# Routing the two tiles of a batch pair together instead of one after the other

### What does this kernel compute?

```python
x = attn_out.transpose(0, 2, 1, 3).reshape(B, S, H * D)     # B, S, H * D = 2, 768, 512
logits = einsum('bsd,de->bse', x, w_gate)                    # E = 8
local_gate = sigmoid(einsum('bsd,de->bse', x, w_local))
for b in range(B):
    prev_e = -1
    for s in range(S):
        fresh_e = argmax(logits[b, s])
        e = fresh_e if s == 0 or local_gate[b, s] < 0.5 else prev_e
        prev_e = e
        p = softmax(logits[b, s])
        out[b, s] = p[e] * (relu(x[b, s] @ w1[e]) @ w2[e])
# then: y = (sigmoid(causal_conv5(out)) * (out @ w_val)) @ w_out
```

### What was edited?

The routing is done once for a pair of tiles. One transpose takes the picks of both tiles, with batch 1 on partitions of its own; one hold copy and two scans run over both batches at once; two small copies carry the last rank of one batch over to the other; one route product gives 2 x 10 columns. In the loop VectorE does place and choose in even steps and run_experts in odd ones, and TensorE does route in even and transpose in odd steps, right behind the row products. The first scatters come one step later each, and the last step of the loop has two. GpSimd computes four halves of the first expert's low weights in place of five, and VectorE the fifth. After the loop the transpose of the last pair stands behind early_rows and the late rows of tile 8. Buffers that are not shown change shape to match.

```diff
+ROWS = 3 * Q + E
+BOTH = Q + E
...
-        route_rhs = sb("route_rhs", [Q + E, E + 2], F32R)
+        route_rhs = sb("route_rhs", [ROWS, B, E + 2], F32R)
+        fold = sb("fold", [BOTH, E])
...
-        hold = sb("hold", [E, 2, P])
-        member_rank = sb("member_rank", [Q + E, 2, P], F32R)
-        member = member_rank[0:E]
+        hold = sb("hold", [BOTH, P])
+        member_rank = sb("member_rank", [ROWS, 2, P], F32R)
+        member = member_rank[0:BOTH]
         member_f = member.bitcast(F32)
-        rank_own = member_rank[Q:Q + E]
+        rank_own = member_rank[2 * Q:ROWS]
+        other_count = sb("other_count", [BOTH, 2])
...
-        def ps_late_route(t):
-
-            at = (t - TILES + LATE) // 2 * (E + 2)
-            return (ps_xT if t % 2 else ps_route)[:, at:at + E + 2]
+        def ps_routed(p):
+
+            routed = ps_xT if p == TILES // 2 - 1 else ps_route
+            return routed[:, 0:B * (E + 2)].rearrange("p (t n) -> p t n", t=B)
...
-                pool.wait_ge(slot_ok, min(t + 1, TILES - LATE) if t < TILES - LATE else TILES)
+                pool.wait_ge(slot_ok, t // B * B + B if t < TILES - LATE else TILES)
...
             for t in range(TILES - 1):
                 scale_qk(t + 1, (t + 1) % RING, (t + 1) % 2)
-                half = t - SPLIT_FROM - 1
-                if t == 4:
-                    scatter(0)
                 if t >= 4:
+                    scatter(t - 4)
+                if t == TILES - 2:
                     scatter(t - 3)
-                if t == TILES - 2:
                     low_late(TILES - 4)
                     low_late(TILES - 3)
-                if half >= 0:
+                half = {6: 0, 8: 1, 9: 2, 10: 3}.get(t)
+                if half is not None:
                     split_lo_half(half // 2, half % 2)
...
+            for b in range(B):
+                own = slice(b * Q, b * Q + E)
+                nc.vector.tensor_copy(route_rhs[own, b, 0:E], ident[own, own])
+                nc.vector.tensor_copy(route_rhs[own, b, E:E + 1], iota_col[:, :])
+                nc.vector.memset(route_rhs[2 * Q + b * Q:2 * Q + b * Q + E, b, E:E + 2].bitcast(F32), 1.0)
+                nc.vector.tensor_copy(fold[own, :], ident[own, own])
...
-            def choose(t):
-
-                q = t % 2
-                dve.wait_ge(logit_ok, t + 1)
-                nc.vector.max(top_v[:, q, :], logit[:, t, 0:E])
-                link(nc.vector.tensor_scalar(fresh[:, q, :], logit[:, t, E:E + 1], fresh_below[:, 0:1], None, ALU.is_lt))
-                if t == B - 1:
+            def choose(p):
+
+                t = B * p
+                dve.wait_ge(logit_ok, t + B)
+                for b in range(B):
+                    nc.vector.max(top_v[:, b, :], logit[:, t + b, 0:E])
+                link(nc.vector.tensor_scalar(fresh[:, :], logit[:, t:t + B, E], fresh_below[:, 0:1], None, ALU.is_lt))
+                if p == 0:
                     nc.vector.memset(fresh_below[0:1, :], FRESH_BELOW)
-                link(nc.vector.max_index(top_i[:, q, :], top_v[:, q, :], logit[:, t, 0:E]))
-                link(nc.vector.tensor_copy(top_f[:, q, :], top_i[:, q, 0:1]))
-                if t >= 2:
-                    dve.wait_ge(pickT_ok, t - 1)
-                nc.vector.tensor_scalar(pick[:, q, 0:E], iota8_ps, top_f[:, q, :], fresh[:, q, :],
-                                        ALU.is_equal, ALU.mult)
-                nc.vector.tensor_scalar(pick[:, q, Q:Q + E], ones8_ps, fresh[:, q, :], None,
-                                        ALU.is_gt).then_inc(pick_ok, 1)
-
-            def run_experts(t):
-
-                q = t % 2
-                dve.wait_ge(pickT_ok, t + 1)
-                if t >= 2:
-                    dve.wait_ge(route_ok, t - 1)
-                link(nc.vector.tensor_copy(hold[:, q, :], ps_pick[Q:Q + E, 0:P]))
-                link(nc.vector.tensor_tensor_scan(member[:, q, :], hold[:, q, :], ps_pick[0:E, 0:P],
-                                                  member_f[:, q, P - 1:P] if t >= B else 0.0, ALU.mult, ALU.add))
+                nc.vector.max_index(top_i[:, 0, :], top_v[:, 0, :], logit[:, t, 0:E])
+                link(nc.vector.max_index(top_i[:, 1, :], top_v[:, 1, :], logit[:, t + 1, 0:E]))
+                link(nc.vector.tensor_copy(top_f[:, :], top_i[:, :, 0]))
+                if p:
+                    dve.wait_ge(pickT_ok, p)
+                for b in range(B):
+                    nc.vector.tensor_scalar(pick[:, b, 0:E], iota8_ps, top_f[:, b:b + 1], fresh[:, b:b + 1],
+                                            ALU.is_equal, ALU.mult)
+                nc.vector.tensor_scalar(pick[:, B:2 * B, 0:E], fresh[:, :].unsqueeze(2).broadcast_to([P, B, E]), 0.0, None,
+                                        ALU.is_equal).then_inc(pick_ok, 1)
+
+            def run_experts(p):
+
+                q = p % 2
+                dve.wait_ge(pickT_ok, p + 1)
+                if p >= 2:
+                    dve.wait_ge(route_ok, p - 1)
+                link(nc.vector.tensor_copy(hold[:, :], ps_pick[2 * Q:ROWS, 0:P]))
+                link(nc.vector.tensor_tensor_scan(member[:, q, :], hold[:, :], ps_pick[0:BOTH, 0:P],
+                                                  member_f[:, 1 - q, P - 1:P] if p else 0.0, ALU.mult, ALU.add))
                 link(nc.vector.tensor_tensor_scan(rank[:, q, :], ones_ps, member_f[:, q, :],
-                                                  rank[:, 1 - q, P - 1:P] if t else 0.0, ALU.mult, ALU.add))
-                nc.vector.tensor_tensor(rank_own[:, q, :], rank[:, q, :], member_f[:, q, :], ALU.mult).then_inc(rank_ok, 1)
-
-            def place(t):
-
-                q = t % 2
-                dve.wait_ge(route_ok, t + 1)
-                link(nc.vector.tensor_scalar(far[:, q, :], ps_route[:, E + 1:E + 2], float(CAP), FAR, ALU.is_gt, ALU.mult))
-                nc.vector.tensor_copy(route_tok[:, t, :], ps_route[:, 0:E + 2])
-                link(nc.vector.tensor_scalar(slot_f[:, t:t + 1], ps_route[:, E:E + 1], far[:, q, :], None, ALU.add))
-                nc.vector.tensor_copy(slot_u[:, t:t + 1], slot_f[:, t:t + 1]).then_inc(slot_ok, 1)
-
-            def place_late():
-
-                at = TILES - LATE
-                for q, routed in enumerate((ps_route, ps_xT)):
-                    both = routed[:, 0:2 * (E + 2)].rearrange("p (t n) -> p t n", t=2)
-                    tiles = slice(at + q, TILES, 2)
-                    link(nc.vector.tensor_scalar(late_far[:, q, :], both[:, :, E + 1], float(CAP), FAR, ALU.is_gt, ALU.mult))
-                    nc.vector.tensor_copy(route_tok[:, tiles, :], both)
-                    link(nc.vector.tensor_tensor(slot_f[:, tiles], both[:, :, E], late_far[:, q, :], ALU.add))
-                    nc.vector.tensor_copy(slot_u[:, tiles], slot_f[:, tiles]).then_inc(slot_ok, 2)
+                                                  rank[:, 1 - q, P - 1:P] if p else 0.0, ALU.mult, ALU.add))
+                link(nc.vector.tensor_copy(other_count[Q:BOTH, q:q + 1], rank[0:E, q, P - 1:P]))
+                nc.vector.scalar_tensor_tensor(rank_own[:, q, :], rank[:, q, :], other_count[:, q:q + 1], member_f[:, q, :],
+                                               ALU.add, ALU.mult).then_inc(rank_ok, 1)
+                link(nc.vector.tensor_copy(other_count[0:E, 1 - q:2 - q], rank[Q:BOTH, q, P - 1:P]))
+
+            def place(p):
+
+                dve.wait_ge(route_ok, p + 1)
+                tiles = slice(B * p, B * p + B)
+                link(nc.vector.tensor_scalar(far[:, tiles], ps_routed(p)[:, :, E + 1], float(CAP), FAR, ALU.is_gt, ALU.mult))
+                nc.vector.tensor_copy(route_tok[:, tiles, :], ps_routed(p))
+                link(nc.vector.tensor_tensor(slot_f[:, tiles], ps_routed(p)[:, :, E], far[:, tiles], ALU.add))
+                nc.vector.tensor_copy(slot_u[:, tiles], slot_f[:, tiles]).then_inc(slot_ok, B)
...
-                dve.wait_ge(route_ok, t + 1)
-                nc.vector.tensor_scalar(slot_hots[t - (TILES - LATE)], slot_iota[:, :], ps_late_route(t)[:, E:E + 1], None,
+                dve.wait_ge(route_ok, t // B + 1)
+                nc.vector.tensor_scalar(slot_hots[t - (TILES - LATE)], slot_iota[:, :], ps_routed(t // B)[:, t % B, E:E + 1], None,
...
-                if 3 <= t < TILES - LATE + 3:
-                    place(t - 3)
-                if t >= 1:
-                    choose(t - 1)
-                if t >= 2:
-                    run_experts(t - 2)
+                if t % B == 0 and t >= 2 * B:
+                    place(t // B - 2)
+                if t % B == 0 and t >= B:
+                    choose(t // B - 1)
+                if t % B == 1 and t > B:
+                    run_experts(t // B - 1)
 
             hot_slots(TILES - 4)
+            hot_slots(TILES - 3)
             sum_logits(TILES - 1)
-            choose(TILES - 1)
-            run_experts(TILES - 2)
-            hot_slots(TILES - 3)
-            run_experts(TILES - 1)
```

(105 more changed lines are left out.)

### What did one profiled run look like?

The page is one execution under the profiler, slowest core; times in us unless marked ns, Lnnn a source line. Parts: engine busy times, 40 slices in busy tenths (PEclk is TensorE's granted clock), DMA queues, the critical chain, the costliest instruction groups (busy, mean ns, idle before and its releaser), DMA issues.

```text
span 345.0 us, 6786 instructions
## 1 busy us (share of the span) xinstructions
PE 337.2 (98%) x2558; PEld 304.9 (88%) x2558; DVE 236.2 (68%) x513; ACT 177.2 (51%) x300; POOL 68.9 (20%) x66
## 2 busy tenths in 40 slices
PE   8999999979999999999999999999999999999996
PEld 7888888869989889899899898998999898889986
DVE  5779999986974826818629357277183799999910
ACT  2334555514734635628346357274473887577422
POOL 3634899944000000000000000000220650000000
DMA  7999999343894593693764936937321450100112
GB/s 192 417 410 405 403 404 399 139 170 124 279 339 175 161 345 121 262 330 124 252 234 125 349 138 235 345 113 259 108 63 48 139 155 30 61 32 30 65 61 91
DMA packets 31148, 70.15 MB, mean 203 GB/s; under 512 B 2704, under 2 KB 3216, under 8 KB 30608
## 3 DMA queue, kind: packets, MB, share of 16 engines
q1 hardware_dynamic: 26192, 59.25, 47.4%
q0 software_dynamic: 1920, 6.29, 5.5%
q10 hardware_dynamic: 3008, 4.22, 3.3%
HBM read 55.08 MB, written 14.68 MB: 202 GB/s over the span
## 4 chain that ended last, share of the span: by engine, by line
PE 85%; DVE 8%; ACT 2%; DMA 2%; issue 2%; POOL 0%; SPq 0%; DVEq 0%; ACTq 0%; POOLq 0%
PE bank L1274 81%; DMA qkv_sb<-qkv 2%; DVE w_raw L1205 2%; PE bank L1431 2%; ACT w_raw L771 1%; DVE scores_sb L914 1%; DVE w_sp L1169 1%; DVE bank L961 1%; DVE member_rank L959 1%; ACT w_raw L773 1%; PE bank L1344 1%; DVE w_raw L1220 0%; DVE hold L958 0%; PE bank L1477 0%; DVE x_all L1177 0%
## 5 line engine op out<-in xcount | busy, mean ns | idle before, releaser
L1274 PE MATMUL bank<-w_sp,h_sp 128*128 128x512 f32 (+1 forms) x480 | 106.8, 381 | 0.1
L1274 PEld LDWEIGHTS bank<-w_sp,h_sp 128*128 128x128 f32 x480 | 86.4, 188 | 16.8 <-DVE w_raw L1220 0.3
L1274 PE MATMUL bank<-x_sp,w_sp 128*128 128x256 f32 x768 | 93.6, 283 | 0.0
L1274 PEld LDWEIGHTS bank<-x_sp,w_sp 128*128 128x128 f32 x768 | 93.1, 192 | 0.5
L1004 DVE TENSOR_TENSOR w_sp<-w_raw,w_sp 128x1024 fp32r<-128x1024 f32 x63 | 74.4, 1221 | 11.8 <-ACT w_sp L631 11.5
L631 ACT ACTIVATE w_sp<-w_raw 128x1024 fp32r<-128x1024 f32 x68 | 68.5, 1056 | 13.6 <-PE bank L1274 13.6
L1084 DVE SCALAR_TENSOR_TENSOR h_sp<-bank,h_sp 128x512 fp32r<-128x512 f32 x32 | 22.0, 689 | 57.4 <-ACT h_sp L670 57.4
L670 ACT ACTIVATE h_sp<-bank 128x512 fp32r<-128x512 f32 x32 | 19.1, 598 | 46.5 <-PE bank L1274 46.5
L574 POOL DMA_INDIRECT x_all<-y_slots,early_u x3 | 3.8, 1277 | 165.2 <-DMA y_slots<-y_out 164.6
L1274 PE MATMUL bank<-w_sp 128*128 128x384 f32 x192 | 35.5, 338 | 0.5 <-ACT w_sp L757 0.5
L1274 PEld LDWEIGHTS bank<-w_sp 128*128 128x128 f32 x192 | 33.5, 188 | 2.0 <-DVE w_sp L1169 0.8
(11 more groups left out here) (147 smaller groups left out, 381.5 us busy)
## 6 DMA issues: line engine op xcount, KB each, us to landing
w_raw<-w SPq DMA_DIRECT2D x32, 1024.0 KB, 5.7
qkv_sb<-qkv SPq DMA_DIRECT2D x22, 512.0 KB, 12.4
x_slots<-zeros SPq DMA_DIRECT2D x4, 1024.0 KB, 15.0
x_in<-x_slots SPq DMA_DIRECT2D x7, 512.0 KB, 6.8
y_slots<-y_out ACTq DMA_DIRECT2D x7, 512.0 KB, 5.5
out<-x_in SPq DMA_DIRECT2D x11, 256.0 KB, 2.0
w_raw<-w_val SPq DMA_DIRECT2D x1, 1024.0 KB, 5.2
w_raw<-w_out SPq DMA_DIRECT2D x1, 1024.0 KB, 6.3
```

The lines of the kernel that those rows point to most:

```text
L1274: return nc.tensor.matmul(o, lhsT, rhs, start=start, stop=stop, skip_group_check=free)
```

### How fast was the old version?

| | |
|---|---|
| median of three runs | 346.91 us |
| span of the profiled execution | 345.0 us |
| PE, PEld busy over the span | 98%, 88% |
| DVE, ACT, POOL busy over the span | 68%, 51%, 20% |
| PE busy, 10 to 60 us / 70 to 75 us | 10.00 of 10 us / 3.40 of 5 us |
| DVE busy, 40 to 60 us / 60 to 75 us | 18.20 of 20 us / 13.80 of 15 us |
| POOL busy, 40 to 60 us / 60 to 75 us | 17.96 of 20 us / 12.29 of 15 us |
| DMA share, 10 to 60 us / 60 to 75 us | 1.02 to 1.04 / 0.44 to 0.64 |
| granted TensorE clock, all of 0 to 140 us | 1.00 |
| chain that ended last, 10.0 to 56.6 us | PE in every piece |
| the same, 56.6 to 75.2 us | DVE, but for a transpose of 0.28 us |

### What did the forecast say?

It took TensorE's chain of waits as the bound up to 56.6 us, then scatters and rows read back; the last late rows' 0.6 us gain passes unchanged through the TensorE-bound experts, giving 346.3 us, range 345.2 to 347.3.

### What happened to the run time?

Change in run time: +4.9%.

The kernel after takes 364.16 us (median of four runs, 363.88 to 364.44), against 346.9 us of the kernel before measured with it. The ratio is 1.0486, with a 95% interval of 1.0469 to 1.0504: 17.3 us slower.

The account below looks back on a forecast made before the run.

Parts of the forecast that it names:

- loses about a third of its routing work and stops being close: In the loop: VectorE, nearly full before, was to lose about a third of its routing work and no longer limit.
- TensorE saves 0.2 us a step, 0.4 to 1.2 us of it at the end of the loop: Loop to 56.6 us: one route product and pick transpose per pair saves 1.8 us over nine steps, 0.4 to 1.2 arriving.
- The cap by the tile transfers: Tile 9's state product started only 0.45 us after GpSimd's k, which had waited for the transfer; not all 1.8 us arrives.
- early_rows at 70.4 us and last late rows at 75.4: Behind the loop: early_rows start at about 70.4 us, last late rows at 75.4 instead of 76.02, a gain of 0.6 us.
- The term for the second scatter: Last loop step: two scatters cost GpSimd about 1.2 us more, given back in part by tile 9's earlier arrival.
- The step from there to the rows: Behind the loop: from the scatter's end to the rows being there, 5.0 us as before (65.13 to 70.10).
- The strongest way to the other side: Tile 9 lands no earlier, two scatters stretch: early_rows at 71.8, last late rows at 76.8, kernel 347.7 us; no separate chance.
- The experts behind are bound by TensorE and pass that on unchanged: Experts behind the first stage pass the 0.6 us gain on; VectorE's added weight half falls into 0.98 us of idling.

### Why was the prediction wrong?

The prediction gave 346.3 us, with a range of 345.2 to 347.3; the kernel after takes 364.16 us, 17.3 us more than before. The main cause: in the paired routing VectorE's small operations have two or more elements a partition and both source and target in SBUF, and such an operation waits for GpSimd, mostly until it pauses. Up to the start of expert 0, the first expert, where the first stage ends, the kernel after had lost 12.85 us (91.25 instead of 78.40). With these operations alone changed back to one element or a source in PSUM, expert 0 began at 81.96 us, 9.3 of them earlier, and the kernel took 353.42 us.

**VectorE "loses about a third of its routing work and stops being close": this step failed.** It counted VectorE's operations and took each to last as long as before, 0.15 to 0.22 us for the small ones. The old ones had one element, or read ones from PSUM. The new pick operation of 16 elements took 0.16 us when it met no GpSimd work, but 5.12 and 4.13 us when it met GpSimd's scatter, weight half and scaling of q (and k) in a row. TensorE idled 10.6 us for it in four waits. That the operand is the cause is shown from both sides: the kernel before took 350.31 instead of 347.94 us with only its ones moved from PSUM to SBUF, and a pause of 0.12 us, put into GpSimd's work in the kernel after, ended the wait of VectorE at 45.70 instead of 48.04 us. The Trainium skill has the rule in SBUF — State Buffer, section "Who interferes with whom": VectorE in a two-port mode contends with GpSimd for one port pair, the one that issues first "gets the shared pair for the whole instruction", and the other fully blocks. The Trainium skill, VectorE: DVE Perf Modes, section "What auto-detection actually checks", gives as the condition of the two-port mode 2×_2P a single source and the target in SBUF, with outermost non-unit dimensions both even or equal. The trace agrees as to which operations wait: those of 2, 8 and 16 elements from SBUF to SBUF did, those that read their data from PSUM did not. It differs in the length: the operation of 5.12 us began in a scatter of GpSimd's and then let the weight half, q and k pass, three more instructions and not the one in progress.

**What the clock costs was left out of the sum.** From 44 to 48 us nothing ran on TensorE, and from 48 to 54 us its granted clock was 0.50, 1.2 instead of 2.4 GHz; a state product of 1.09 us took 1.97. With unused products in the waits of the kernel after, VectorE waited as long as before, the clock stayed at 1.00, and expert 0 began at 86.32 instead of 91.25 us. So of the 12.85 us, 4.9 are slow clock, and the other 7.9 are waits less what the change saves. The 9.3 us above hold both kinds, waits for GpSimd and slow clock behind them.

**TensorE saves 0.2 us a step, 0.4 to 1.2 us of it at the end of the loop.** The direction was right and both sizes too low. Steps of the paired kernels in which TensorE waited for nothing took 4.75 or 4.85 us, by the distance between two starts of the row products, against 5.31 in the kernel before: 0.5 us a step, as the products next to the one left out also follow each other more closely. The cap by the tile transfers was real: without the VectorE waits TensorE waited 0.84, 0.76 and 0.81 us for three of them. Still the rows and logits of the last tile began at 66.39 us instead of 68.37, 2.0 us earlier.

**Behind the loop, early_rows at 70.4 us and last late rows at 75.4.** These are the rows of expert 0 that are read back from HBM, and the products that add the last tiles directly. Without the VectorE waits they were at 71.57 and 78.10, and expert 0 still began 3.6 us later than in the kernel before. The term for the second scatter was right: it ended at 65.53 us, where the sum implies 65.4. The step from there to the rows, taken over as 5.0 us, was too small: it took 6.0, of which 3.4 instead of 2.2 us went by before the read was requested; why is open. Then 4 us of idle time brought the slow clock again, 0.76 in 70 to 80 us, and from early_rows to the last late rows it took 6.5 us instead of the 5.0 of the sum. The strongest way to the other side, two scatters that stretch, came near with early_rows at 71.8 by luck: the scatters took 1.01 and 0.97 us and did not stretch. It too missed the clock. In another order, with the last pair's transpose in front of early_rows, a weight half behind the scatters and six unused products, they were at 69.93 and 74.04.

**"The experts behind are bound by TensorE and pass that on unchanged": right for the experts, wrong for the end.** The experts took 188.08 instead of 187.95 us, so the weight half that VectorE took over cost at most 0.13 us. But behind them, after a branch in TensorE's program, came a wait of 3.5 us for no engine, and a slow clock (0.57 in 286 to 290 us): 3.05 and 1.27 us, a quarter of the loss. It is not a matter of the routing. The kernel before, with 14 unused products at its start done as 4 wider ones, had a wait of 3.62 us at that place and took 351.87 instead of 347.14 us; with six unused products fewer it waited 0.47 us there, as before. The kernel after with products added had none in one case, and in another one of 2.75 us a few instructions later. What is shown is that TensorE's own program ahead of that place decides, and not the routing or the timing: all kernels with the same TensorE program agree, with starts of expert 0 that differ by up to 9.3 us. That it is the position of the code, and that TensorE waits there for its own instructions, is the likely reading, as a packet of an instruction queue moves during the wait and none of that queue just before it; the rule by which a position is good or bad stays open.

The paired routing can pay all the same. With operations that do not wait for GpSimd, the other order behind the loop and six unused products that also shift the code, the kernel took 344.91 us beside 346.82 of the kernel before (ratio 0.9947, 0.9930 to 0.9963). How much of that is the pairing is not shown, as no run gave the kernel before a better order behind the loop.

### What carries over to other kernels?

Before small VectorE operations are merged, ask of each whether source and target both lie in SBUF and whether it now has more than one element a partition while GpSimd works; a source in PSUM or one-element operations are the cheaper form even if there are more of them. Where a wait can't be avoided in front of TensorE, price the slow clock behind it as well, and fill it if there is harmless work. Compare the whole span after any edit of TensorE's program: a wait marked "issue" behind a branch, far from the edit, can come and go with the length of the code.

### What did the hardware show?

- Two elements a partition are enough for VectorE to wait for GpSimd, with source and target in SBUF: a two-element threshold took 0.87 us and a two-element cast 1.15 us where each has 0.2 us otherwise; in the kernel before, where the same operations had one element, none took over 0.2 us.
- An operation of two SBUF sources can wait as well: the shift of the logits (128x96) took 1.32 us beside a weight half on GpSimd and 0.26 us elsewhere.
- Each wait of the small operations of 2 to 16 elements ended 0.01 to 0.05 us behind the end of a GpSimd operation, and mostly at the first one with a gap behind it. A gap of 0.12 us was enough; in the operation of 5.12 us the end of a scatter, a weight half, q and k went by without one. In five cases VectorE got in without a visible gap: two-element casts of 3.10, 4.32 and 0.32 us, and 8-element operations of 0.97 and 0.38 us. What decides between these is open.
- A scatter on GpSimd can hold VectorE up too: the waits of 5.12, 4.13, 3.10 and twice 2.91 us all began inside one, and went through the rest of it.
- The wait behind the branch was 3.4 to 3.8 us in the six kernels that had it at the first value product, and 0.3 to 0.5 us in the other eight, one of which waited 2.75 us two products later.
